# Hash products in the ring of score banks, at one place per head; GpSimd rounds the inputs; the nets' operands elsewhere in SBUF

**Trace summary.** How to read it: one execution, slowest core, us unless ns; L and a number is a source line. 1 busy time by engine, 2 the same in 40 slices (tenths; PEclk the granted TensorE clock), 3 DMA queues, 4 the chain that set the end, 5 groups by cost and what they waited for, 6 DMA issues and landing times.

```text
span 800.5 us, 10771 instructions
## 1 busy us (share of the span) xinstructions
PE 774.4 (97%) x3744; PEld 650.4 (81%) x3744; DVE 359.5 (45%) x524; ACT 437.4 (55%) x795; POOL 396.8 (50%) x359
## 2 busy tenths in 40 slices
PE   3899999999999999999999999999999999999997
PEld 2899888898998877788888888888888888888886
DVE  2688888888887333342322423232222322232222
ACT  2578888888888444444444544454444444444443
POOL 3224665665655667644454443544534445444451
PEclk9899999999999999999999999999999999999999
DMA  6656768778864263333333333333233432342321
GB/s 166 149 125 154 180 153 183 184 157 188 191 162 104 67 161 93 89 86 102 106 88 96 97 90 105 92 93 104 83 103 93 144 106 84 100 148 90 105 67 53
DMA packets 50485, 94.86 MB, mean 119 GB/s; under 512 B 11136, under 2 KB 13184, under 8 KB 50432
## 3 DMA queue, kind: packets, MB, share of 16 engines
q1 hardware_dynamic: 50432, 94.18, 45.2%
HBM read 66.06 MB, written 3.24 MB: 87 GB/s over the span
## 4 chain that ended last, share of the span: by engine, by line
PE 89%; POOL 4%; issue 2%; DVE 2%; ACT 2%; DMA 1%; SPq 1%; ACTq 0%; POOLq 0%; DVEq 0%
PE ring L778 32%; PE out_acc L761 9%; PE ring L802 8%; PE trans L802 8%; PE trans L742 8%; PE ring L800 7%; PE trans L800 7%; PE ring L730 4%; PE ring L731 4%; PE out_acc L717 3%; POOL wi_lo L370 1%; POOL wo_lo L375 1%; DMA y_qk<-lo 1%; POOL lo L311 1%; DVE neg_max L604 0%
## 5 line engine op out<-in xcount | busy, mean ns | idle before, releaser
L375 POOL TENSOR_TENSOR wo_lo<-w_raw,wo_hi 128x512 fp32r<-128x512 f32 x96 | 123.8, 1289 | 268.3 <-ACT wo_hi L516 268.3
L778 PE MATMUL ring<-x_hi,wi_hi 128*128 128x512 f32 x384 | 152.2, 396 | 1.3 <-POOL wi_lo L370 0.9
L778 PE MATMUL ring<-x_lo,wi_hi 128*128 128x512 f32 x384 | 151.3, 394 | 0.0
L778 PE MATMUL ring<-x_hi,wi_lo 128*128 128x512 f32 x384 | 151.3, 394 | 0.0
L523 ACT ACTIVATE act_raw<-ring 128x512 f32<-128x512 f32 x96 | 57.4, 598 | 147.3 <-PE ring L778 147.3
L370 POOL TENSOR_TENSOR wi_lo<-w_raw,wi_hi 128x512 fp32r<-128x512 f32 x96 | 127.3, 1326 | 0.5 <-ACT wi_hi L510 0.5
L475 ACT ACTIVATE probs<-ring,neg_max 128x768 f32<-128x768 f32 x96 | 86.6, 902 | 50.2 <-DVE neg_max L604 48.7
L604 DVE TENSOR_REDUCE neg_max<-ring 128x1 f32<-128x768 f32 x96 | 91.3, 951 | 41.4 <-PE ring L731 41.3
L668 DVE SCALAR_TENSOR_TENSOR act_raw<-act_raw,ring 128x512 f32<-128x512 f32 x48 | 33.0, 688 | 161.1 <-ACT act_raw L523 161.1
L665 DVE SCALAR_TENSOR_TENSOR act_raw<-act_raw,s_col 128x512 f32<-128x512 f32 x48 | 41.5, 865 | 141.1 <-ACT act_raw L523 141.1
L614 DVE TENSOR_TENSOR pt_lo<-trans,pt_hi 128x512 fp32r<-128x512 f32 x144 | 93.8, 680 | 3.0 <-ACT pt_hi L483 2.9
(11 more groups left out here) (85 smaller groups left out, 1324.2 us busy)
## 6 DMA issues: line engine op xcount, KB each, us to landing
w_raw<-in_w_in SPq DMA_DIRECT2D x96, 256.0 KB, 2.8
w_raw<-in_w_out SPq DMA_DIRECT2D x96, 256.0 KB, 2.6
raw<-in_qk SPq DMA_DIRECT2D x16, 384.0 KB, 3.4
x_qk<-hi SPq DMA_DIRECT2D x32, 192.0 KB, 4.3
y_qk<-hi SPq DMA_DIRECT2D x32, 192.0 KB, 4.7
y_qk<-lo SPq DMA_DIRECT2D x32, 192.0 KB, 5.2
inv_rows<-inv_dram SPq DMA_DIRECT2D x16, 384.0 KB, 5.3
v_raw<-in_v SPq DMA_DIRECT2D x16, 192.0 KB, 4.0
```

The lines of the kernel that those rows point to most:

```text
L375: g.tensor_tensor(wo_lo[u % 2][:], w_raw[:, (2 * u + 1) % RW], words(wo_hi[u % 2][:]), ALU.subtract).then_inc(wo_lo_done, 1)
L778: m = mm(hid[u % 2], a[u % 2][:, w], c[:, x], start=n == 0, stop=n == 3 * KT - 1)
```

**Old kernel.**

| what | us |
|---|---|
| median of 3 runs (lowest, highest) | 801.51 (800.86, 802.66) |
| the profiled execution's own time, its span | 802.33, 800.5 |
| PE busy | 774.4 (97%) |
| DVE busy, ACT busy, POOL busy | 359.5, 437.4, 396.8 |
| mean granted TensorE clock, share of full speed | 0.995 |
| PE's share of the chain that ended last | 89% |

**Task.**

```python
q_bits = (np.einsum('bhsd,dk->bhsk', q, proj) > 0)     # 6 bits; k_bits alike
q_bucket = np.sum(q_bits * powers, axis=-1)
mask = q_bucket[:, :, :, None] == k_bucket[:, :, None, :]
scores = np.where(mask, scale * np.matmul(q, k.transpose(0, 1, 3, 2)), -1000000000.0)
attn = np.exp(scores - np.max(scores, axis=-1, keepdims=True))
attn = attn / (np.sum(attn, axis=-1, keepdims=True) + 1e-09)
x = np.matmul(attn, v)               # -> (1536 tokens, 512)
h = x @ w_in1                        # 512 -> 2048
x = (s * np.maximum(h, 0.0) ** 2 + b) @ w_out1
h = x @ w_in2
return (h * np.clip(h + 3.0, 0.0, 6.0) / 6.0) @ w_out2
```

**Change tried.** Hash products get a place in the ring's order like a unit (`RING`): a head's six products go in one run into a ring pair, after the fourth part of the value products in the fifth step of the head two before, and one DVE instruction turns both halves into bits. A unit's scores then wait for whatever held their pair of banks two places before. GpSimd does the rounded copies of queries, keys and values, in its third and sixth steps; ACT reads both halves of the value products. The nets' weight and activation tiles and `ident` are allocated earlier; by the sizes of the tiles ahead of them, `w_raw` to `act_lo` then start at multiples of 512 bytes in a partition, as `x_hi` and `x_lo` do before and after.

```diff
+def ring_order():
+    order = [(None, 0)]
+    for u in range(NU):
+        order.append((u, None))
+        if u == 2:
+            order.append((None, 1))
+        if u % QT == QT - 2 and u // QT + 2 < NH:
+            order.append((None, u // QT + 2))
+    return order
...
         x_hi = sb("x_hi", [P, KT * TOK], F32R)
         x_lo = sb("x_lo", [P, KT * TOK], F32R)
+        w_raw = sb("w_raw", [P, RW, 512])
+        wi_hi, wi_lo = sbs(2, "wi_hi", [P, KT * P], F32R), sbs(2, "wi_lo", [P, KT * P], F32R)
+        wo_hi, wo_lo = sbs(2, "wo_hi", [P, DM], F32R), sbs(2, "wo_lo", [P, DM], F32R)
+        act_raw = sbs(2, "act_raw", [P, BLK])
+        act_hi, act_lo = sbs(2, "act_hi", [P, BLK], F32R), sbs(2, "act_lo", [P, BLK], F32R)
...
         probs = [probs_all[:, i * SEQ:(i + 1) * SEQ] for i in range(NP)]
+        ident = sb("ident", [P, P])
...
         def scores_at(u):
-            return ring[u % 2][:, :, 0:HALF]
+            return ring[UNIT_PLACE[u] % 2][:, :, 0:HALF]
+        def hash_at(h):
+            return ring[HASH_PLACE[h] % 2][:, :, 0:HALF]
...
# POOL
+            def split_high(h):
+                pool.wait_ge(scaled, h + 1)
+                if h:
+                    pool.wait_ge(parts_placed[(h - 1) % 2], ((h - 1) // 2 + 1) * 96)
+                    pool.wait_ge(z_ready, h)
+                    pool.wait_ge(lo_done, h)
+                g.tensor_copy(hi[:], raw[h % 2][:]).then_inc(hi_done, 1)
+            def values_high(h):
...
+                g.tensor_copy(v_two[h % 2][:, :, own(h)], v_raw[h % 2][:]).then_inc(v_hi_done, 1)
...
-                if t == 2 and h % 2 == 0 and h >= 4:
+                if t == 2 and h + 2 < NH:
+                    split_high(h + 2)
+                    split_low(h + 2)
+                if t == 3 and h % 2 == 0 and h >= 4:
                     add_mean(pair)
-                if t == 4 and h + 2 < NH:
-                    split_low(h + 2)
                 if t == 5:
+                    values_high(h)
                     values_low(h)
...
# ACT
                 if t == 3 and h:
-                    read_first_half(h - 1)
+                    read_products(h - 1, 0)
+                if t == 5 and h:
+                    read_products(h - 1, 1)
...
# DVE
-                vec.tensor_scalar(bits[:, c * HALF:(c + 1) * HALF], out_acc[0:ZR, 0:HALF], threshold[:], weight[:],
-                                  ALU.is_gt, ALU.mult).then_inc(bits_done, 1)
+                vec.tensor_scalar(halves(bits[:]), hash_at(h)[0:ZR], threshold[:], weight[:], ALU.is_gt, ALU.mult
+                                  ).then_inc(bits_done, 1)
...
-                if t == 0 and h and h + 1 < NH:
-                    hash_bits(h + 1, 0)
-                if t == 1 and h and h + 1 < NH:
-                    hash_bits(h + 1, 1)
-                if t == 5 and h:
-                    read_second_half(h - 1)
+                if t == 5 and h + 2 < NH:
+                    hash_bits(h + 2)
                 if i < NU:
                     row_max(i)
...
# PE
+            def ring_free(k):
+                if k >= 2:
+                    u, h = RING[k - 2]
+                    if h is None:
+                        pe.wait_ge(exp_done, u + 1)
+                    else:
+                        pe.wait_ge(bits_done, h + 1)
+            def hash_products(h):
                 pe.wait_ge(lo_done, h + 1)
-                if h or c:
-                    pe.wait_ge(bits_done, 2 * h + c)
-                if c == 0 and h >= 3:
-                    pe.wait_ge(c1_read, h - 2)
-                cols = slice(c * HALF, (c + 1) * HALF)
-                for k, (w, a) in enumerate(((0, hi), (1, hi), (0, lo))):
-                    m = mm(out_acc[:, 0:HALF], proj_w[:, w], a[:, cols], start=k == 0, stop=k == 2)
+                ring_free(HASH_PLACE[h])
+                for c in range(2):
+                    cols = slice(c * HALF, (c + 1) * HALF)
+                    for k, (w, a) in enumerate(((0, hi), (1, hi), (0, lo))):
+                        m = mm(hash_at(h)[:, c], proj_w[:, w], a[:, cols], start=k == 0, stop=k == 2)
                 m.then_inc(z_ready, 1)
...
-                if u >= 2:
-                    pe.wait_ge(exp_done, u - 1)
+                ring_free(UNIT_PLACE[u])
...
-                if t == 5 and h + 2 < NH:
-                    hash_products(h + 2, 0)
-                if t == 0 and h and h + 1 < NH:
-                    hash_products(h + 1, 1)
...
                 if n >= 0 and n % QT < 4:
                     value_products(n // QT, n % QT)
+                if t == 4 and h + 2 < NH:
+                    hash_products(h + 2)
```

More of the change, by code:

```diff
@@ L62, in last_group @@
     return h * GROUPS + (QT * t + QT - 1) // 4
+def ring_order():
[7 more added lines that the diff above has]
+    return order
+RING = ring_order()
+UNIT_PLACE = {u: k for k, (u, _) in enumerate(RING) if u is not None}
+HASH_PLACE = {h: k for k, (_, h) in enumerate(RING) if h is not None}
 def build(nc, qk, v, proj, w_in1, w_out1, w_in2, w_out2, s, b, out):
@@ L108, in build @@
         inv = sb("inv", [P, NH, 2, QT])
-        ident = sb("ident", [P, P])
         q_scale = sb("q_scale", [P, 1])
@@ L114, in build @@
         weight = sb("weight", [ZR, 1])
[L116 to L120, removed]
         s_col, b_col = sb("s_col", [P, 1]), sb("b_col", [P, 1])
@@ L212, in place_bits @@
                 x, placed, rows = x_qk[h % 2], bits_placed[h % 2], slice(HD, XR)
-                sp.wait_ge(bits_done, 2 * h + 2)
+                sp.wait_ge(bits_done, h + 1)
                 sp.dma_start(words(x[rows, 0]), words(bits[0:2 * BITS])).then_inc(placed, 16)
@@ L309, in split_low @@
                     pool.wait_ge(parts_placed[(h - 1) % 2], ((h - 1) // 2 + 1) * 96)
-                    pool.wait_ge(z_ready, 2 * h)
+                    pool.wait_ge(z_ready, h)
                 g.tensor_tensor(lo[:], raw[h % 2][:], words(hi[:]), ALU.subtract).then_inc(lo_done, 1)
+            def values_high(h):
+                pool.wait_ge(v_loaded[h % 2], h // 2 * 16 + 16)
+                if h >= 2:
+                    pool.wait_ge(pv_ready, 2 * h - 2)
+                g.tensor_copy(v_two[h % 2][:, :, own(h)], v_raw[h % 2][:]).then_inc(v_hi_done, 1)
             def values_low(h):
@@ L396, in _ @@
             scale_queries(0)
+            split_high(0)
             split_low(0)
@@ L400, in _ @@
             scale_queries(1)
+            split_high(1)
             split_low(1)
@@ L460, in _ @@
             sc = nc.scalar
[L462 to L468, removed]
             def exponential(u):
@@ L483, in turned_high, with read_products @@
                 sc.activation(pt_hi[:, *blocks(n)], turned_at(n), ACT.Copy).then_inc(pt_hi_done, 1)
[L485 to L492, removed]
+            def read_products(h, c):
+                act.wait_ge(pv_ready, 2 * h + c + 1)
                 if h % 2 == 0 and h >= 4:
@@ L497, in read_first_half @@
                     act.wait_ge(odd_moved, (h // 2) * 16)
-                sc.activation(home(h)[:, 0:OW // 2], out_acc[:, 0:OW // 2], ACT.Copy).then_inc(c0_read, 1)
+                sc.activation(home(h)[:, c * (OW // 2):(c + 1) * (OW // 2)], out_acc[:, 0:OW // 2], ACT.Copy
+                              ).then_inc((c0_read, c1_read)[c], 1)
             def x_high(pair):
@@ L548, in read_acc @@
                         sc.activation(result[:, m], acc[m][:], ACT.Copy).then_inc(copied_act, 1)
-            split_high(0)
-            split_high(1)
             for i in range(NU + LAG):
@@ L560, in _ @@
                         turned_high(n)
[L561 to L565, removed]
+                if t == 5 and h % 2 == 0 and 4 <= h:
                     x_high((h - 4) // 2)
@@ L574, in _ @@
             hidden(0)
-            read_first_half(NH - 1)
+            read_products(NH - 1, 0)
             wo_high(1)
+            read_products(NH - 1, 1)
             for u in range(1, NUNIT):
@@ L593, in _, with hash_bits @@
             vec = nc.vector
-            def hash_bits(h, c):
-                dve.wait_ge(z_ready, 2 * h + c + 1)
+            def hash_bits(h):
+                dve.wait_ge(z_ready, h + 1)
                 if h:
                     dve.wait_ge(bits_placed[(h - 1) % 2], ((h - 1) // 2 + 1) * 32)
-                vec.tensor_scalar(bits[:, c * HALF:(c + 1) * HALF], out_acc[0:ZR, 0:HALF], threshold[:], weight[:],
-                                  ALU.is_gt, ALU.mult).then_inc(bits_done, 1)
+                vec.tensor_scalar(halves(bits[:]), hash_at(h)[0:ZR], threshold[:], weight[:], ALU.is_gt, ALU.mult
+                                  ).then_inc(bits_done, 1)
             def row_max(u):
@@ L615, in turned_low @@
                                   ).then_inc(pt_lo_done, 1)
[L617 to L624, removed]
             vec.memset(q_scale[0:HD], SCALE).then_inc(cols_done, 1)
@@ L638, in _ @@
             dve.wait_ge(consts_done, 9)
-            hash_bits(0, 0)
-            hash_bits(0, 1)
+            hash_bits(0)
```

(40 more changed lines are left out.)

**Effect.** Change in run time: +2.1%.

The changed kernel takes 818.65 us in the median of four runs (813.38 to 823.63), against 801.70 before (median of four): a ratio of 1.0211, 95% interval 1.0186 to 1.0237. It is slower by 17 us where I forecast 795.5. The profiled execution took 813.38 us, the shortest of the four, against 802.33 for the one profiled before, so the two traces show some 11 of the 17 us.

A forecast was written before the change was run, and what follows sets the result against it. TensorE was taken to bound both stages, busy for 97% of the span. From 801.5 us, 5.8 for the nets' addresses and a further 0.2 came off, giving 795.5 us, 8 in 10 between 788.5 and 802.5.

The forecast's parts named there:

- the term for the attention stage: Attention stage: most of the hash's saving is given back, so 14 heads come out even, within 5 us either way.
- The addresses: Nets: the new addresses take 0.06 us off each of 96 steps, 5.8 us less; about three chances in four.
- The one hash of six products against VectorE's waits: Attention heads: one run of six saves TensorE time, but waits for DVE's bits give most of it back.
- the 0.2 I had: Attention heads: one hash run of six takes about 1.1 us of TensorE, 0.2 us less per head.
- One round of bits less: Start of the kernel: one round of bits falls away, gaining perhaps 0.5 us.
- The way to the other side that I named: Attention heads: addresses change nothing; GpSimd's rounded copies and close-packed units hold PE 0.3 us more per head, ending near 806 us.

**Why the prediction was wrong.**

**The main cause.** TensorE's hash waits for `lo`, the rest that GpSimd subtracts, because there is only one pair of `hi` and `lo`, and GpSimd may write it only when the DMAs have carried the head before away. With a second pair and nothing else changed, the kernel took 793.93 us instead of 818.65: this wait, with the lower clock behind it, costs 24.7 us. It overran the 9.2 us that the addresses gave (792.36 us with the new addresses alone, against 801.60).

**The step that failed** is the term for the attention stage, "14 heads come out about even, between 5 us less and 5 us more": they lost some 26 us. It weighed the hash's own products against VectorE's work, and mentioned the copies on GpSimd only as a way to lose 0.3 us a head. It did not ask when `lo` is ready and when the hash wants it. The trace of before had the answer, in the timeline of GpSimd and TensorE, here for two heads:

```profile
105.70 1.82 POOL L311 TENSOR_TENSOR lo<-raw,hi 128x768 fp32r<-128x768 f32 x1 [4.37 <-ACT hi L468]
...
107.58 0.62 PE L717 MATMUL out_acc<-hi,proj_w 128*128 128x384 f32 x2 [0.65 <-POOL lo L311]
...
164.28 1.84 POOL L311 TENSOR_TENSOR lo<-raw,hi 128x768 fp32r<-128x768 f32 x1 [3.46 <-ACT hi L468]
...
166.18 0.61 PE L717 MATMUL out_acc<-hi,proj_w 128*128 128x384 f32 x2
```

In the second of them `lo` ended at 166.12 us and the hash began at 166.18. No wait is shown, yet there was next to no slack: in all 13 heads from 45 to 230 us the hash began 0.05 to 0.06 us after `lo` ended, and so it did in the first one above, where it had waited 0.65 us for `lo`. The change lets the hash ask some 1.5 us earlier (in the trace of before the sixth unit's scores began at 164.68 us, the hash behind them at 166.18), ahead of the sixth unit's scores and turns, and counts on an earlier split to meet it. Where the split stayed as it was, with the rounding on ScalarE, the hash waited 1.3 us in every head and the kernel took 818.06 us. Where the split came early, it had to wait for the DMAs.

**Why the DMAs were late.** GpSimd's addition of the means moved behind the splits, and SyncE, which works in order, waits for it before it gathers a head's sums. So that transfer and one of 384 KB went out 1.5 us later, right ahead of the loads and the six DMAs that carry `hi` and `lo` away, the parts. In the first head with such an addition the last parts took 7.6 us from issue to landing in the median, and 4.9 us when only the addition was put back ahead of the splits; that kernel took 797.52 us. In the changed kernel the DMA engines were full there, from 90 to 104 us (a share of 1.00 and more in every two microseconds). The Trainium skill, "DMA: Bandwidth & Descriptors", section "Queues, rings and completion order", says that one sequencer's DMAs go through one ring on each engine, consumed in ring order; the trace agrees, as all 50,432 of its transfer packets are in one queue and the three pairs of parts of that head, in the order of their issue, landed after 5.8, 6.4 and 7.6 us in the median.

**The clock added to it.** In the changed kernel, after a wait of 2.9 us for `lo`, the granted clock was 0.50 (1.2 GHz) for the next three microseconds, and the head that followed took 16.3 us where one without a wait took 14.95. Behind a wait of 2.02 us in the same trace the clock stayed at 1.00, and the head that followed took 15.07 us. The length of the wait alone does not decide it: with only GpSimd's new work and the new addresses, the clock was 0.50 from 106 to 108 us, behind a wait of 1.90 us. The Trainium skill, "TensorE: Matmul & The Clock Gate", section "What's actually happening" in "Part 1: The HAM clock gate", says "the default state is throttled, and activity releases the throttle"; the trace agrees, with 0.14 us of products in the three microseconds before the drop.

**What was right.** The addresses do cost time: with them alone changed, a net step fell from 5.54 to 5.44 us. I had 0.06 us for it, because I took the second products, at 2.74 us, as already free of it; they fell as well, to 2.72, and the first to 2.72. So a remainder by 512 that a product's two operands share, which I took the second products to have already, does not account for all of it, and which property of the new addresses counts was not tried. The one hash of six products against VectorE's waits came out nearly even too, as said: with no wait for `lo`, a head took 14.94 us against 14.71 with the hash as before, and the whole kernel 793.93 against 792.36. TensorE's busy time in these heads was 14.35 us against 14.57, near the 0.2 I had, and the turns' waits of 0.34 and 0.25 us for VectorE gave that back and a little more. One round of bits less let the first scores start at 15.03 instead of 15.37 us, 0.3 us where I said 0.5 and put 0.2 into the sum.

The way to the other side that I named was that GpSimd's copies and the close-packed units hold TensorE for 0.3 us a head. With both in place and a second pair of `hi` and `lo` a head was 0.23 us longer than with the hash as before (14.94 against 14.71), so that price was about right, but it was not what made the kernel slower. The loss was some 2 us a head, by a wait for transfers that this way did not name and that also lowered the clock.

**What stays open.** With the hash one step later and the order on GpSimd as in the changed kernel, the kernel still took 806.40 us, with four waits of 1.6 to 5.2 us and one of 0.3 in the later heads; why some heads' transfers land so much later than others' was not taken apart.

**What to carry to other kernels.**

Before moving a consumer forward, put its start beside the end of what it reads in the trace of before: a pair that meets within 0.1 us, as here in every head, can show no wait and yet have no slack. Where one buffer is filled, carried off by DMAs and filled again, follow the whole round trip, and read which instruction the DMA issuer waits for in its order; an addition moved by one step on an engine that is busy half the time cost 21 us here. When a change has several parts, price each alone: the new addresses were worth 9.2 us and were hidden by what the other two cost.

**What the runs showed of the hardware.**

Where the operands lie in SBUF changes the rate of TensorE's products: twelve products of 512 columns started over 2.80 us at the old addresses and over 2.72 us at the new ones, 233 and 227 ns each, at a granted clock of 1.00 in both. The Trainium skill, "TensorE: Matmul & The Clock Gate", section "Wait — 56ns, not 53.3ns?", gives 215.7 ns for 512 columns at the full clock; these products were slower than that in either place, and the measurement decides. With those addresses alone changed the kernel went from 801.60 to 792.36 us. A GpSimd addition of 1.85 us moved behind two other instructions took the median landing of the same two DMAs from 4.9 to 7.6 us.
